# Reordering the VectorE queue of a fused attention and two-MLP kernel: earlier weight sums, later block sums, and another order for the last low parts

**Profiler page.** The page is one execution under the profiler, slowest core; times in us unless marked ns, Lnnn a source line. Parts: engine busy times, 40 slices in busy tenths (PEclk is TensorE's granted clock), DMA queues, the critical chain, the costliest instruction groups (busy, mean ns, idle before and its releaser), DMA issues.

```text
span 560.9 us, 7933 instructions
## 1 busy us (share of the span) xinstructions
PE 555.1 (99%) x2679; PEld 466.4 (83%) x2679; DVE 430.8 (77%) x594; ACT 290.2 (52%) x503; POOL 320.8 (57%) x282
## 2 busy tenths in 40 slices
PE   8999999999999999999999999999999999999997
PEld 5545544689999999989999999999999999998896
DVE  4359988677677799942049498999999999999953
ACT  6888889326444597432154265443434446825330
POOL 1026365388665653574284476757676896534662
PEclk9999999999999999999999999999999999999999
DMA  5254442122211112213013011112211111110421
GB/s 166 77 176 146 136 136 51 35 74 100 71 56 57 57 57 66 85 37 113 1 41 111 0 58 56 58 58 70 93 62 57 57 57 56 57 58 1 155 89 67
DMA packets 30007, 41.49 MB, mean 74 GB/s; under 512 B 17040, under 2 KB 19088, under 8 KB 29968
## 3 DMA queue, kind: packets, MB, share of 16 engines
q1 hardware_dynamic: 29824, 40.99, 23.0%
q10 hardware_dynamic: 144, 0.00, 0.0%
HBM read 38.15 MB, written 2.80 MB: 73 GB/s over the span
## 4 chain that ended last, share of the span: by engine, by line
PE 89%; DVE 4%; DMA 2%; issue 2%; ACT 1%; POOL 0%; SPq 0%; ACTq 0%; DVEq 0%
PE ps L1757 44%; PE ps L1924 12%; PE ps L1839 10%; PE ps L1690 9%; PE ps L1826 6%; PE ps L1678 3%; PE ps L1941 3%; PE ps L1696 2%; DVE act_lo L1256 2%; DMA qk_raw<-in_qk 1%; PE ps L1682 1%; ACT x_lo L786 1%; DMA sums<-x_raw 1%; DVE x_raw L1067 1%; ACT x_hi L786 0%
## 5 line engine op out<-in xcount | busy, mean ns | idle before, releaser
L644 POOL TENSOR_TENSOR w_lo<-s_sum,w_hi 128x384 fp32r<-128x384 f32 x112 | 126.8, 1146 | 83.6 <-ACT w_hi L755 83.5
L644 POOL TENSOR_TENSOR w_lo<-w_raw,w_hi 128x384 fp32r<-128x384 f32 x109 | 128.0, 1183 | 76.8 <-ACT w_hi L755 76.2
L1757 PE MATMUL ps<-x_hi,w_hi 128*128 128x448 f32 x420 | 154.3, 367 | 0.2 <-POOL x_lo L655 0.2
L1757 PE MATMUL ps<-x_hi,w_lo 128*128 128x448 f32 x420 | 153.4, 365 | 0.0
L1757 PE MATMUL ps<-x_lo,w_hi 128*128 128x448 f32 x420 | 153.3, 365 | 0.0
L755 ACT ACTIVATE w_hi<-s_sum 128x384 fp32r<-128x384 f32 x112 | 57.2, 523 | 122.1 <-DVE s_sum L1130 52.1
L1757 PEld LDWEIGHTS ps<-x_hi,w_hi 128*128 128x128 f32 x420 | 78.9, 188 | 8.1 <-POOL x_lo L655 0.9
L1757 PEld LDWEIGHTS ps<-x_hi,w_lo 128*128 128x128 f32 x420 | 78.9, 188 | 6.3
L1757 PEld LDWEIGHTS ps<-x_lo,w_hi 128*128 128x128 f32 x420 | 78.9, 188 | 6.1
L755 ACT ACTIVATE w_hi<-w_raw 128x384 fp32r<-128x384 f32 x109 | 54.9, 512 | 22.2 <-PE ps L1826 10.0
L1690 PE MATMUL ps<-probs,v_ones 128*65 128x448 f32 x144 | 56.6, 540 | 0.2 <-DVE x_raw L1067 0.2
(11 more groups left out here) (220 smaller groups left out, 1091.0 us busy)
## 6 DMA issues: line engine op xcount, KB each, us to landing
w_raw<-in_w_out SPq DMA_DIRECT2D x27, 384.0 KB, 3.2
w_raw<-in_w_in SPq DMA_DIRECT2D x16, 384.0 KB, 4.0
qk_raw<-in_qk SPq DMA_DIRECT2D x11, 480.0 KB, 4.2
w_raw<-in_w_gate SPq DMA_DIRECT2D x12, 384.0 KB, 2.9
w_raw<-in_w_val SPq DMA_DIRECT2D x12, 384.0 KB, 3.7
v_ones<-in_v SPq DMA_DIRECT2D x12, 224.0 KB, 3.2
recip_row<-recips SPq DMA_DIRECT2D x12, 224.0 KB, 3.2
out<-sq SPq DMA_DIRECT2D x6, 224.0 KB, 1.9
```

What stands on the lines that cost most here:

```text
L644: pool.tensor_tensor(w_lo[:, c], source, w_hi[:, c].bitcast(F32), ALU.subtract).then_inc(w_lo_done, 1)
L1757: last = pe.matmul(ps[:, base(s) + BANK_OF[j], 0:S], w[:, w_c], x[:, xs(j, c)], start=(j in (P1, P5, P7, P6) and c == 0 and w is w_hi and ...
```

**Starting point.**

| | before |
|---|---|
| time, median of 3 | 562.67 us |
| time of the profiled execution | 562.67 us |
| span in the profile | 560.9 us |
| TensorE (PE) busy | 555.1 us (99%) |
| VectorE (DVE) busy | 430.8 us (77%) |
| GpSimd (POOL) busy | 320.8 us (57%) |
| ScalarE (ACT) busy | 290.2 us (52%) |
| granted TensorE clock | 1.00 |

**Computes.**

```python
# q, k, v: (2, 12, 448, 64); x of the two MLPs: 896 tokens by 768
scores = cap * np.tanh(scale * (q @ k.T) / cap)          # soft-capped attention
attn = exp(scores - max) / (sum + 1e-09)
x = (attn @ v), heads joined                              # (896, 768)
h = x @ w_in                                              # 768 x 2048
y = np.maximum(0.01 * h, h) @ w_out                       # 2048 x 768
xn = y / sqrt(mean(y * y) + 1e-6) * rms_g
g, val = xn @ w_gate, xn @ w_val                          # 768 x 1536 each
out = (g * sigmoid(g) * val) @ w_out2                     # 1536 x 768
```

**Patch.** It changes no operation, only when each is issued. In attention, the sums and the split of the first unit's weights and the loads of its panels come one pair of heads earlier. Two input block sums move from unit 5 to unit 6, and others by one unit within 3 to 5. In unit 7, two weight sums for unit 8 move behind `take_p5` and three `h_lo`. The `h_lo` of F6, and `hidden_21(7)`, move ahead of `take_p5(8)`, and those of F7 ahead of `take_p7(8)`. The last eight pieces F12 to F15 are split in the order of the pieces (both batches of F12, then of F13, and so on), all behind the weight sums of unit 9; before, the four of batch 0 came ahead of those sums and the four of batch 1 behind. In unit 11 `keep_p1` moves behind `y_hi(B21, 2)` and `square(2, 3)`, and `take_p5` behind `y_lower(B21, 2)` and `y_t4(2)`.

```diff
-        BLOCK_SUMS = {3: [(0, P5)], 5: [(0, P7)], 6: [(0, P6), (0, P3), (1, P5)], 9: [(1, P7)], 10: [(1, P6), (1, P3)]}
+        BLOCK_SUMS = {2: [(0, P5)], 3: [(0, P7)], 5: [(0, P6)], 6: [(0, P3), (1, P5)], 7: [(1, P7)], 9: [(1, P6)], 10: [(1, P3)]}
...
-        LATE_F = [F[f][b] for b in range(B) for f in range(N1 - LATE, N1)]
-        H += [(blk, c) for blk in (B22, B21, T4) for c in range(KH)] + F[9] + F[10] + F[11] + LATE_F
+        H += [(blk, c) for blk in (B22, B21, T4) for c in range(KH)] + [part for f in range(9, N1) for part in F[f]]
...
# sync
-                if 0 < p < 5:
-                    load_raw(p - 1, w_in[p - 1])
+                if p < 4:
+                    load_raw(p, w_in[p])
...
# GpSimd; ScalarE has the same with weight_hi
-                if 0 <= p - 4 < 7:
-                    weight_lo(p - 4)
+                if 0 <= p - 3 < 7:
+                    weight_lo(p - 3)
...
# ScalarE, unit 8
-            h_hi(*LATE_F[:LATE])
+            h_hi(*F[12], *F[13])
             weight_hi(widx(s, D5))
-            h_hi(*LATE_F[LATE:])
+            h_hi(*F[14], *F[15])
...
# ScalarE, unit 11
-            keep_p1(s)
             y_hi(B21, 2)
             square(2, 3)
+            keep_p1(s)
...
# VectorE
-            H_SUMS = {3: blocks(T1, 0, 1, 2) + blocks(T3, 0), 4: blocks(T3, 1, 2) + blocks(T2, 0, 1), 5: blocks(T2, 2) + blocks(T4, 0, 1)}
+            H_SUMS = {3: blocks(T1, 0, 1, 2), 4: blocks(T3, 0, 1, 2), 5: blocks(T2, 0, 1, 2), 6: blocks(T4, 0, 1)}
...
             s = U1 - 1
-            s_parts(U1)
+            s_part(U1, P5)
+            s_part(U1, P7)
             take_p5(s)
             h_lo(*blocks(B11, 0, 1, 2))
+            s_part(U1, P6)
+            s_part(U1, P3)
             take_p7(s)
...
-            h_lo((T2, 2))
+            h_lo((T2, 2), *F[6])
+            hidden_21(s)
...
             s = U1
             take_p5(s)
-            h_lo(F[6][0])
+            h_lo(*F[7])
             take_p7(s)
-            h_lo(F[6][1])
             take_p6(s)
-            hidden_21(s - 1)
-            h_lo(*F[7], *F[8], *blocks(B22, 0, 1, 2), *blocks(B21, 0, 1, 2), *blocks(T4, 0, 1, 2))
+            h_lo(*F[8], *blocks(B22, 0, 1, 2), *blocks(B21, 0, 1, 2), *blocks(T4, 0, 1, 2))
             for f in range(9, 12):
                 h_lo(*F[f])
-            h_lo(*LATE_F[:LATE])
             s_parts(s + 1)
-            h_lo(*LATE_F[LATE:])
+            for f in range(12, N1):
+                h_lo(*F[f])
...
             result_c21(2)
+            y_lower(B21, 2)
+            y_t4(2)
             take_p5(U2)
-            y_lower(B21, 2)
             take_p7(U2)
-            y_t4(2)
             y_lower(T4, 2)
```

More of the change, by code:

```diff
@@ L834, in _ @@
                 exp(p, 1 + int(p == 0))
-                if 0 <= p - 4 < 7:
-                    weight_hi(p - 4)
+                if 0 <= p - 3 < 7:
+                    weight_hi(p - 3)
             keep_p1(0)
```

**Effect.** The kernel now needs 0.81% more time.

The changed kernel takes 567.52 us (median of 6, 567.07 to 569.09) against 562.87 us for the kernel before, measured beside it (median of 6). The ratio is 1.0081, with a 95% interval of 1.0062 to 1.0100: about 4.6 us slower. The profiled execution took 566.88 us, with a span of 565.1 us against 560.9. Busy times hardly moved (TensorE 555.8 us, VectorE 431.9, GpSimd 319.8, ScalarE 290.4), and so nearly all of the loss is waiting.

The account below looks back on a forecast made before the run. TensorE was taken to bound the kernel nearly everywhere, with VectorE the limit in unit 8. 562.67 + 2.2 (unit 8) + 0.3 (unit 11) - 0.3 (attention) = 564.9, taken as 564.6 us, range 562.0 to 566.3.

Parts of the forecast that it names:

- The last eight low parts: Unit 8: F15 of batch 0 becomes seventh of eight, ending about 240.8 instead of 234.9; 39 matmuls, 8.0 us, still follow.
- The front of the queue: Unit 8: two weight sums, 0.55 us each, enter VectorE's full stretch; about 0.3 us of idle goes, giving 241.6.
- Unit 11: Start of unit 11: take_p5 behind two y operations is done at 329.9, TensorE wants it at about 329.6: plus 0.3.
- Attention: In attention the earlier weight sums can save about 0.3 us, as TensorE waits there for almost nothing.
- A further 0.3 us: Other low parts may be less delayed by GpSimd (0.6 against 1.4 us), so 564.9 was taken as 564.6 us.

**Why the prediction of "slower" was right, and its size wrong.**

The forecast was 564.6 us, 1.9 over before, with a range to 566.3. The measured time was 567.52 against 562.87: the direction was right, the size was less than half of the measured 4.6 us, and the range missed it.

The main cause of the measured outcome is that the change reorders VectorE's queue where VectorE has no idle time. That is so in unit 8, the first unit of the second layer (U1 in the diff), up to its last low part. Work that had stood in free time moved into this full stretch, and operations that TensorE waits for moved behind others, there and at the start of unit 11 (U2). With the order of the last eight low parts, the front of the queue in unit 7 and VectorE's order at the start of unit 11 all put back, the kernel took 562.51 us, ratio 0.9997 to before (0.9980 to 1.0014), though attention and all else kept the change. From its first to its last matmul unit 8 took 38.24 us in that kernel, 42.36 with the whole change and 39.00 before.

**The last eight low parts: right, and 0.4 us short.** The prediction said that the low part of F15 of batch 0, needed ahead of all of batch 1's work, becomes seventh of eight behind unit 9's weight sums, and that TensorE then has 39 matmuls left, 8.0 us. In the trace seven low parts in a row end the wait at 241.8 (241.6 was predicted), and 39 matmuls follow in 8.25 us. This order alone, on the kernel before, stretched unit 8 from 39.0 to 40.8 us, where the prediction's numbers without its front term give 1.4 us (240.8 + 8.0 - 247.4), and the kernel by a ratio of 1.0024 (1.0008 to 1.0039). The prediction put TensorE's loss at this place before the change at 1.3 us; the start times of the matmuls give 1.1 (four steps from 238.45 to 240.38).

**The front of the queue: the step that failed.** The prediction counted two of unit 8's weight sums at "0.55 us each", less 0.3 us of idle time, as what moves into the full stretch: 0.8 us. The mechanism was right and the term was mis-sized. The two sums held the queue up by 1.95 us: in the changed kernel `take_p7` of unit 7 starts 4.10 us behind `take_p5`, and with the front of the queue put back 2.15 us. One of them took 1.38 us, not 0.55, from 201.01 to 202.39, while a split of a weight ran on GpSimd:

```profile
200.75 1.22 POOL L643 TENSOR_TENSOR w_lo<-s_sum,w_hi 128x384 fp32r<-128x384 f32 x1 [1.26 <-ACT w_hi L754]
```

The idle time that went was 0.34 us, as predicted, so 1.6 us were left, not 0.8. The trace has the same: counted from the start of unit 8, TensorE's last restart came at 34.1 us in the changed kernel, and at 32.5 with the late order alone new. The prediction has 33.2 for it (241.6 - 208.4). That the absolute time came out nearly right was luck, as the profiled execution reached unit 8 0.7 us earlier. With the front put back in the changed kernel, unit 8 shrank by 2.3 us, from 42.4 to 40.05, and the ratio fell from 1.0081 to 1.0055. In length unit 8 lost 3.4 us where 2.2 was predicted. The two input block sums that moved into unit 7, which the prediction left out, took 1.97 us there, in free time: `take_p5` behind them still waited 0.27 us for TensorE.

**Unit 11: right mechanism, term mis-sized.** The prediction gave 0.3 us for `take_p5` behind the last two y operations. It measured 1.5 us (22.38 to 23.90), and all of it came back, to 22.40, with VectorE's order alone put back. The prediction has the two operations start as soon as the row ahead of them has ended, and `take_p5` done 3.45 us after that row's start (329.9 - 326.45). It was done 4.4 us after it: the first operation waited 0.80 us for ScalarE, and they took 0.99 and 1.41 us. That is 1.0 us of the 1.2 that the term was short of; the rest is what TensorE's restart costs beyond its idle time.

**Attention: not settled.** The prediction took 0.3 us off for the earlier weights. With them attention's last matmul gave way to the first layer at 104.8 us in the changed kernel (104.5 to 105.5 in the others that had them); without them it was 105.2 and 104.7, so attention itself got no shorter beyond that spread. The profiled execution did reach unit 8 0.7 us earlier, 0.4 of it by the end of attention and the rest by a short wait for GpSimd at 115 us that it did not have. Of the six kernels with the earlier weights five did not have this wait and the sixth had it, and none put the weights alone back, so the saving is not shown either way. A further 0.3 us was taken off because other low parts might be less delayed by GpSimd; VectorE's busy time rose instead, from 430.8 to 431.9 us.

**The waits for the takes in unit 8: not foreseen, and mostly masked.** The change also put the low parts of F6 and F7 ahead of `take_p5` and `take_p7`. In the changed kernel that made two new waits of 0.66 and 0.73 us. With this order alone put back they were gone, but the waits for low parts grew from 1.7 to 2.2 us, as VectorE's queue ended only 0.6 us earlier, counted from the start of unit 8. When the queue is the limit, a wait upstream mostly moves downstream.

**Open ends.** The timed executions show the parts together, but not each alone. With the late order alone put back the ratio was 1.0077 and with unit 11's order alone put back 1.0084, against the change's 1.0081, though the traces have unit 8 shorter by 0.8 us and unit 11 by 1.5. With the low parts of F6 and F7 alone put back it was 1.0136, and the executions of 569.78 to 572.0 us among these have no trace. The sizes of the single parts rest on one profiled execution of each kernel.

**What to carry to other kernels.**

Where an engine's queue runs without idle time up to a consumer's deadline, write down for each operation moved in it whether it leaves free time or enters it, and price it by its length in the place where it lands: a sum that takes 0.55 us alone took 1.38 beside GpSimd. In such a stretch order the queue by the consumer's order, and keep work for the next stage from moving ahead of operations that this stage needs (the weight sums of unit 9 behind all eight late low parts were not tried). Don't add up the consumer's waits to price it: compare the length of the stretch from its first to its last matmul, as a later wait can mask the earlier ones.

**What the runs showed of the hardware.**

**VectorE operations with two SBUF inputs wait for GpSimd.** In unit 11 of the changed kernel GpSimd's timeline has

```profile
330.03 1.01 POOL L643 TENSOR_TENSOR w_lo<-w_raw,w_hi 128x384 fp32r<-128x384 f32 x1
331.04 1.50 POOL L661 TENSOR_TENSOR sq_acc<-sq_acc,sq 128x448 f32<-128x448 f32 x1
```

and VectorE's `y_t4` starts at 331.62 and ends at 333.03, 0.5 us behind the end of GpSimd's add (332.54), so it took 1.41 us. The operations that read PSUM and one SBUF tile took 0.61 or 0.62 us everywhere in this stretch, whatever GpSimd did. The low parts are either 0.61 or up to 1.44 us long in the same way. The Trainium skill, page "SBUF — State Buffer", section "SBUF: two separate sides", says that the engines share a pair of ports which the first to start holds for its whole instruction, against a VectorE operation with two SBUF inputs; these rows agree.

**A restart costs TensorE about 0.25 us beyond the idle time shown.** Matmuls start every 0.203 to 0.207 us here but are listed as 0.36 us long, which hides 0.16 us of a wait, and behind a wait the next step takes 0.27 to 0.31 us. In two kernels with unit 11 as in the change (the front of the queue put back, and the low parts of F6 and F7 put back) the idle time was 1.29 and 1.28 us, and unit 11 took 23.9 us instead of 22.38, so 1.5 us were lost. The changed kernel lost the same 1.5 with 1.15 us of idle, as its 36 matmuls ahead of the gap took 7.43 us instead of 7.30.

**TensorE has two paces at a granted clock of 1.00.** In the first and the third layer the matmuls started every 0.203 us in most stretches and every 0.207 in some. In the kernel with all three parts put back, 459 matmuls of the first layer took 94.99 us, against 93.45 before; in the changed kernel only single stretches were at the slower pace, such as the 36 matmuls just named. This may be where executions without a trace lose time; no run shows what sets the pace.

**The granted clock can fall behind short waits.** With the late order alone put back, the granted clock was 0.57 from 219.0 to 222.5 us, right behind three waits of 0.27, 0.66 and 0.73 us, and with the low parts of F6 and F7 alone put back it was 0.57 from 240 to 244 us, behind 0.62, 0.93 and 0.20 us. The matmuls started every 0.37 us there instead of every 0.205, the lower of TensorE's two levels, 1.2 GHz. It cost 1.5 and 1.7 us on the spot. The changed kernel had the same three waits as the first of these, and the kernel before with the late order alone new had 0.63, 0.94 and 0.19 us, with the clock at 1.00 behind them in their profiled executions. So the drop doesn't come each time, and that the waits are its cause is not shown. The Trainium skill, page "TensorE: Matmul & The Clock Gate", section "Part 1: The HAM clock gate", says that the array runs at one of two levels by how busy it has been, and that at the lower one a matmul starts every N/1.2 GHz, for 448 columns an estimated 0.373 us; the steps of 0.37 us agree.
